# Routed-expert tiles: order of the vector engine's work on h, size of the weight pieces, place of one small matmul group

**Profile.** The page is one execution under the profiler, slowest core; times in us unless marked ns, Lnnn a source line. Parts: engine busy times, 40 slices in busy tenths (PEclk is TensorE's granted clock), DMA queues, the critical chain, the costliest instruction groups (busy, mean ns, idle before and its releaser), DMA issues.

```text
span 1019.7 us, 17459 instructions
## 1 busy us (share of the span) xinstructions
PE 958.8 (94%) x5616; PEld 824.0 (81%) x5617; DVE 552.4 (54%) x1092; ACT 441.3 (43%) x756; POOL 142.6 (14%) x173
## 2 busy tenths in 40 slices
PE   6999999999999999999999989986999999989895
PEld 5888988888888888888888968864888777767673
DVE  3653464454464455455454695655444645576772
ACT  2764444444444444444444545333223333344550
POOL 3012001001001001001001002022221122111121
PEclk9999999999999999999999999998999999999997
DMA  8523211211211211211210024367444655687773
GB/s 326 191 99 126 73 42 43 71 34 53 72 40 45 70 36 52 70 38 50 65 35 17 32 67 150 105 188 267 144 132 130 190 168 186 187 258 246 241 241 108
DMA packets 80124, 119.41 MB, mean 117 GB/s; under 512 B 9775, under 2 KB 54959, under 8 KB 74417
## 3 DMA queue, kind: packets, MB, share of 16 engines
q1 hardware_dynamic: 70560, 70.21, 21.6%
q10 hardware_dynamic: 4608, 33.56, 9.3%
q0 software_dynamic: 4880, 14.69, 4.9%
HBM read 82.76 MB, written 13.89 MB: 95 GB/s over the span
## 4 chain that ended last, share of the span: by engine, by line
PE 64%; DMA 8%; DVE 8%; SPq 6%; issue 5%; ACT 4%; ACTq 3%; DVEq 1%; POOL 0%; POOLq 0%
PE ps L1428 24%; PE ps L1445 24%; SPq L458 5%; PE ps L1541 4%; PE ps L1526 4%; DMA GS<-arena 4%; PE ps L1341 3%; PE ps L1349 2%; DMA x_squares<-arena 2%; ACT W L726 2%; DVE ps L1156 2%; DVE W L1144 1%; PE ps L1366 1%; DMA arena<-w 1%; ACTq L767 1%
## 5 line engine op out<-in xcount | busy, mean ns | idle before, releaser
L1445 PE MATMUL ps<-W,GS 128*128 128x512 f32 x1152 | 281.6, 397 | 1.2 <-DVE GS L905 1.2
L1428 PE MATMUL ps<-XS,W 128*128 128x384 f32 x1536 | 279.3, 336 | 2.1 <-DVE XS L868 1.6
L1428 PEld LDWEIGHTS ps<-XS,W 128*128 128x128 f32 x1536 | 269.9, 188 | 8.1 <-DVE XS L868 1.8
L1445 PEld LDWEIGHTS ps<-W,GS 128*128 128x128 f32 x1152 | 213.6, 189 | 50.8 <-issue 3.1
L1541 PE MATMUL ps<-W,XS 128*128 (+1 forms) x696 | 174.7, 409 | 38.8 <-DVE XS L1163 38.7
L1541 PEld LDWEIGHTS ps<-W,XS 128*128 128x128 f32 x696 | 137.0, 199 | 74.0 <-issue 45.0
L901 DVE SCALAR_TENSOR_TENSOR arena<-ps,arena 128x384 f32<-128x384 f32 x128 | 71.2, 556 | 213.0 <-ACT arena L676 212.8
L1526 PE MATMUL ps<-W,XS 128*128 (+1 forms) x696 | 163.9, 390 | 0.8 <-DVE XS L1148 0.7
L672 ACT ACTIVATE arena<-ps 128x384 f32<-128x384 f32 x128 | 62.8, 491 | 228.2 <-PE ps L1428 193.6
L1526 PEld LDWEIGHTS ps<-W,XS 128*128 128x128 f32 x696 | 130.2, 188 | 28.9 <-issue 1.2
L916 DVE CUSTOM_DVE_ANT_0 arena<-arena 128x512 bf16<-128x512 f32 x168 | 116.3, 731 | 0.0
(11 more groups left out here) (166 smaller groups left out, 581.6 us busy)
## 6 DMA issues: line engine op xcount, KB each, us to landing
arena<-w ACTq DMA_DIRECT2D x32, 1024.0 KB, 6.4
GS<-arena SPq DMA_DIRECT2D x232, 64.0 KB, 2.8
x_squares<-arena SPq DMA_DIRECT2D x120, 64.0 KB, 2.4
arena<-kT SPq DMA_DIRECT2D x24, 256.0 KB, 3.0
arena<-qT SPq DMA_DIRECT2D x24, 256.0 KB, 3.3
arena<-v SPq DMA_DIRECT2D x24, 256.0 KB, 4.1
arena<-k SPq DMA_DIRECT2D x24, 256.0 KB, 4.4
x_rows<-arena SPq DMA_DIRECT2D x24, 256.0 KB, 4.7
```

The costliest lines, as they stand in the source:

```text
L1428: last = pe.matmul(ps_h[g % 2], w_in_s[a][:, g // 4, k_, (g % 4) * P:(g % 4 + 1) * P], xs[half][b][:, k_, :], start=(k_ == 0 and a + b == ...
L1445: last = pe.matmul(ps_x[s], GS[:, g % 2, a, s * P:(s + 1) * P], w_out_s[b][:, g, :], start=(g == 0 and a + b == 0), stop=(g == GF - 1 and ...
```

**Timings so far.**

- median of 3 runs: 1022.05 us (1020.28 to 1025.19)
- the profiled execution: 1021.45 us, span 1019.7 us
- PE, PE weight load, DVE, ACT busy: 94%, 81%, 54%, 43% of the span
- 520 to 560 us (dense block): PE busy 40.00 of 40.00 us
- 600 to 640 us (dense block ends, expert tiles begin): PE busy 33.83 of 40.00 us, granted clock 0.91
- 680 to 720 us (first four expert tiles): PE busy 29.50 of 40.00 us, granted clock 0.83
- 760 to 880 us (expert tiles): PE busy 38.98, 37.92, 37.98 of 40.00 us
- 880 to 1000 us (expert tiles): PE busy 35.04, 34.91, 35.37 of 40.00 us; DMA share 0.78 to 0.82
- weight halves split after the first expert's: 28 (14 refills), 2288 ns mean on DVE
- weight loads on ACT's queue: 32 of 1024 KB, median 6.4 us from issue to landing
- the queue of these loads (q10): 4608 packets, 33.56 MB, 9.3% of 16 engines' span
- SP's queue (q1): 70560 packets, 70.21 MB, 21.6% of 16 engines' span

**Computes.**

```python
# attention, per head:  state = gamma * state + k_t v_t^T ;  y_t = scale * q_t state
x = np.ascontiguousarray(attn_out.transpose(0, 2, 1, 3)).reshape(3072, 512)
h = x @ w_in                                            # 512 -> 2048
x = (np.maximum(h, 0) + np.log1p(np.exp(-np.abs(h)))) @ w_out
logits = x @ w_gate                                     # 8 experts
expert_idx = np.argmax(logits, axis=1)
gate_w = softmax(logits)[np.arange(N), expert_idx]
for e in range(8):
    mask = expert_idx == e
    h = np.maximum(x[mask] @ w1[e], 0.0)                # 512 -> 1024
    out[mask] = gate_w[mask, None] * (h @ w2[e])        # 1024 -> 512
```

**Change tried.** Three things. (1) On DVE, `h_transposed(t)` followed by `h_low(t)` (transpose half 0, transpose half 1, low part 0, low part 1) becomes `h_turned(t)`: transpose half 0, low part 0, transpose half 1, low part 1. (2) w1 and w2 lie in DRAM as `[E, 8, P, 512]`; a 1024 KB load of half a weight is made of 512 pieces of 2 KB, where it was 128 pieces of 8 KB. (3) `slots_early`, 18 matmuls of the routing, stands one strip later on PE, and `early_indices`, which reads their result, at g = 13 on DVE, where it was at 12.

```diff
-EXP_AT, RANK_AT, SLOTS_AT = 3, 5, 11
+EXP_AT, RANK_AT, SLOTS_AT = 3, 5, 12
...
+        def half_of(w, p, e):
+            return w[bass.ds(e, 1), 4 * p:4 * p + 4].rearrange("o c p f -> p (o c) f")
+        def pieces(a):
+            return a.rearrange("p (c f) -> p c f", f=WP)        # WP = 512
...
-                    act.dma_start(raw_w[:, cols], src[bass.ds(e, 1), :, cols].rearrange("o p n -> (o p) n")
-                                  ).then_inc(loaded[p], 16)
+                    act.dma_start(pieces(raw_w[:, cols]), half_of(src, p, e)).then_inc(loaded[p], 16)
...
-                elif g == 12:
+                elif g == 13:
                     early_indices()
...
-            def h_transposed(t):
+            def h_turned(t):
                 for n in range(2):
                     dve.wait_ge(s_hq[n], 16 * QT * t + 16 * QT)
                     ...
                     dve.transpose(ps_th[n].rearrange("p (k i a) -> p a k i", a=QT, i=QL),
                                   h_q[n].rearrange("p (a k l) -> p a k l", a=QT, l=QL)).then_inc(s_th, 1)
-
-            def h_low(t):
-                for n in range(2):
-                    dve.wait_ge(s_thi, 2 * t + n + 1)
-                    cols = slice(n * 512, (n + 1) * 512)
-                    dve.tensor_tensor(th[1][:, cols], ps_th[n], th[0][:, cols].bitcast(F32),
-                                      ALU.subtract).then_inc(s_tlo, 1)
+                    h_low(t, n)
+
+            def h_low(t, n):
+                dve.wait_ge(s_thi, 2 * t + n + 1)
+                cols = slice(n * 512, (n + 1) * 512)
+                dve.tensor_tensor(th[1][:, cols], ps_th[n], th[0][:, cols].bitcast(F32),
+                                  ALU.subtract).then_inc(s_tlo, 1)
...
-                h_transposed(j + 1)
-                h_low(j + 1)
+                h_turned(j + 1)
                 scale_y(j, q, sc)
```

More of the change, by code:

```diff
@@ L55 @@
 HALF = KD * FE
+WP = 512
 SHIFT = P.bit_length() - 1
@@ L415, in weight_half @@
             def weight_half(which, p, e):
-                return (w1, w2)[which][bass.ds(e, 1), :, p * HALF // 2:(p + 1) * HALF // 2].rearrange("o p n -> (o p) n")
+                return half_of((w1, w2)[which], p, e)
             def first_weights():
@@ L427, in first_weights @@
                         sp.wait_ge(s_w1, n - 1)
-                    sp.dma_start(stage[n % 2], weight_half(n // 2, n % 2, e0)).then_inc(s_r0[n % 2], 16)
+                    sp.dma_start(pieces(stage[n % 2]), weight_half(n // 2, n % 2, e0)).then_inc(s_r0[n % 2], 16)
             def one(i, half, attend, first):
@@ L1252, in _ @@
             choose(EC, NCH, late, late_wide)
-            h_transposed(0)
-            h_low(0)
+            h_turned(0)
             gate_parts(EC, NCH, late[2], late_wide[0], 2)
@@ L1258, in _ @@
             late_indices()
-            h_transposed(1)
-            h_low(1)
+            h_turned(1)
             steering()
@@ L1265, in _ @@
             slot_gates()
-            h_transposed(2)
-            h_low(2)
+            h_turned(2)
             tile_x_transposed(4, 0, 2)
@@ L1288, in tile @@
                 refill(j + 1, 0, after)
-                h_transposed(j + 1)
-                h_low(j + 1)
+                h_turned(j + 1)
                 scale_y(j, q, sc)
-            h_transposed(TA - 1)
-            h_low(TA - 1)
+            h_turned(TA - 1)
             scale_y(2, 0, 16)
@@ L1302, in _ @@
             refill(TA, 0, flag)
-            h_transposed(TA)
-            h_low(TA)
+            h_turned(TA)
             scale_y(TA - 1, 1, 16)
@@ L1656 @@
         "w_gate_k": np.ascontiguousarray(moe2_w_gate.reshape(KD, P, E).transpose(1, 0, 2)).reshape(P, KD * E),
-        "w1": np.ascontiguousarray(moe2_w1.reshape(E, QT, KD, QL, FE).transpose(0, 1, 3, 2, 4)).reshape(E, P, HALF),
-        "w2": np.ascontiguousarray(moe2_w2.reshape(E, 2, QT, KD, QL, D).transpose(0, 2, 4, 1, 3, 5)).reshape(E, P, HALF),
+        "w1": np.ascontiguousarray(moe2_w1.reshape(E, QT, KD, QL, FE).transpose(0, 1, 3, 2, 4)
+                                   .reshape(E, P, HALF // WP, WP).transpose(0, 2, 1, 3)),
+        "w2": np.ascontiguousarray(moe2_w2.reshape(E, 2, QT, KD, QL, D).transpose(0, 2, 4, 1, 3, 5)
+                                   .reshape(E, P, HALF // WP, WP).transpose(0, 2, 1, 3)),
         "table": constants(),
```

**Outcome.** The kernel now needs 1.2% more time.

| | before | after |
|---|---|---|
| median | 1021.16 us (1019.88 to 1025.19, 4 runs) | 1034.07 us (1033.09 to 1035.2, 4 runs) |
| ratio | | 1.012, 95% interval 1.0088 to 1.0152 |
| span of the profiled execution | 1019.7 us | 1033.4 us |

The change makes the kernel 12.9 us slower. Lines have moved: in the profile after, L1164 is the transpose of h (L1156 before), L1171 its low part (L1163), L754 ACT's high part (L745), L1178 the scaling of y (L1170), L1079 the transpose of x (L1071), L741 ACT's high part of x (L732), L747 the relu (L738), L1152 the low part of a weight half (L1144), L1543 the second product (L1541).

A forecast was written before the change was run, and what follows sets the result against it. PE bounds the dense stage, the loop through DVE and ACT the refill tiles, h-transfer latency the start and end. Terms 15 - 19 - 2 = -6 us gave 1016 us, range 1004 to 1028 us.

The forecast's parts named there:

- The order, 15 us: Turning h half by half on DVE: +1.4 us per refill tile, some 11 of 14 refills in the steady loop, +15 us.
- the first low part comes no sooner: In refill tiles, the new DVE order was not to make the first low part of h ready any earlier.
- The pieces, -19 us: Weight loads in 2 KB pieces spare small transfers the wait behind 8 KB packets: about -19 us, load time unchanged.
- 5 to 6 us in the start: The h transfer of 9.23 us in the start should lose 5 to 6 us.
- 6 us in the x transfers: Late x transfers, like the one of 6.88 us, should together lose 6 us of DVE's waits.
- 5 us at the end: The last h transfer, of 5.79 us, with the earlier first low part should give 5 us.
- perhaps 2 us at the first gather: The first gather should gain perhaps 2 us from the smaller packets.
- The early slots, -2 us: PE's 4.8 us wait for the early slots' lanes goes, but the first expert tile's indices come no sooner: -2 us.
- The other side: Transfers gain little where DVE, 1.4 us later, is the limit: 15 us paid, 7 back, 1030 us; slower had 0.22.

**Why the prediction was wrong.**

I predicted 1016 us, faster, from three terms: 15 us paid for the new order, 19 us won by the 2 KB pieces, 2 us won by the early slots. The kernel became 12.9 us slower, and the main cause is the new order: put alone into the kernel before, it cost 14.6 us (1036.43 against 1021.82 us, ratio 1.0152, 1.0114 to 1.0189). Turned half by half, DVE stands 0.66 us for ACT's copy of each half, where the second transpose used to cover the first copy. In a tile that refills a weight, the way from the first transpose of h to the next transpose of x grew from 3.72 to 5.12 us, and PE, which waits for DVE there, gets each such tile later: the eight last refill periods take 114.74 us in the whole change, 105.01 before.

**The order, 15 us: right, in size and reason.** 1.4 us in each of some 11 tiles were forecast. With the order alone the eleven periods between the twelve refills of the loop grew by 4.3 us (98.84 against 94.57, the first three) and 9.6 us (114.66 against 105.01, the other eight), 1.27 us each; where it is less than 1.4, the later DVE met less of the waits for x transfers (7.4 us from 716 us on before, 1.2 us with the order alone). It was also right that the first low part comes no sooner: in the tile compared PE starts 2.23 us after the first transpose in both. That the delay goes through DVE and not through ACT's relu, which comes 1.4 us later too, rests on four things: in all twelve refill tiles of the loop, before and after, DVE begins the transpose of h the moment the refill is done, so that nothing waits there for the relu; ACT still waits 0.49 us for DVE's next transpose; two more scalings on DVE in the old order lengthened the period by 0.47 us when they lengthened the way on DVE by 0.47 us; and in eight kernels the period was that way plus 8.9 to 9.1 us. No run made the relu alone as late as the new order does: copies put on ACT moved it by 0.2 us only. By the rows it would be the next limit, since it ends at 924.81 us where DVE's transpose of x ends at 925.18 us.

**The pieces, -19 us: this step failed.** "The 2 KB pieces take from the small transfers the wait behind 8 KB packets" was to give 5 to 6 us in the start, 6 us in the x transfers, 5 us at the end and perhaps 2 us at the first gather. The pieces alone gave 0.7 us, ratio 0.9992 (0.9968 to 1.0015), which leaves room for 3 us at most and not for 19. Two errors lie in it. The first is the size of the saving: the packets became as small as I reckoned (9.8% of 16 engines' 1033.4 us over 16896 packets is 0.096 us each), but most small transfers did not get shorter by it. I had priced two single transfers of one trace, and their length changes between runs with the same pieces: over four traces with 8 KB pieces and the old order the long h transfer of the start took 5.57 to 9.23 us and the last one 3.11 to 5.79. With 2 KB pieces alone they took 6.48 and 3.11 us; in the whole change the last one took 6.74. Only the x transfers gained: DVE's waits for them were 3.7 us with the pieces alone, 6.7 to 10.6 in three traces with 8 KB pieces in which DVE came no later. So by these traces the wait behind one large packet was not most of what a small transfer loses beside a weight load; what else it loses there stays open. The Trainium skill, "DMA: Bandwidth & Descriptors", section "Queues, rings and completion order", says that a DMA engine goes round its queues by whole packets, each of several descriptors; with that, cutting the pieces need not shorten the turn as much as I thought. No row here shows the turns themselves.

The second error is where the gain would land: I added up latencies as if nothing waited behind them. With the pieces alone DVE's wait for h fell by 10.1 us (58.0 to 47.9) and its wait for ACT's copy of x rose by 9.7 us (17.6 to 27.3), because in the tiles without a refill PE is full and its products come every 10.88 us in any case. In the refill tiles DVE's way set the period (13.11 us, 13.13 before). In the start the latency is on the path, as I had it: in a trace with 8 KB pieces, of a kernel with DVE work added only in the loop, where the h transfer happened to take 5.57 us instead of 9.23, the refill ahead of the loop was done 2.2 us sooner (708.5 us, 710.8 before). But with the 2 KB pieces that transfer landed only 1.3 us sooner than before, and the x transfer behind it, for which DVE then stood 3.70 us, took that back.

**The early slots, -2 us: right, and too small.** Alone they gave 3.7 us (ratio 0.9972, 0.9947 to 0.9997). I counted only 2 of the 4.8 us that PE stood there, because the first expert tile's indices come no sooner. They don't, but that tile did not hang on them: it hung on the end of the dense block and the last piece of the first expert's weights. With the group moved alone DVE began that piece at 630.79 us, 634.36 before, and the first expert matmul came at 633.74 us, 637.30 before.

**The other side** was named: transfers that gain little because DVE is the limit, 1030 us. The time was near the 1034 us measured. Its reason was half of it: the pieces bring nothing measurable with the old order either, so it is not the later DVE that took their gain.

The three parts measured one by one sum to 14.6 - 0.7 - 3.7 = 10.2 us; together they cost 12.9 us, 9.0 to 15.5 us by the interval, so no interaction is shown.

**What to carry to other kernels.**

When two engines hand halves of a tile back and forth, issue both of the first engine's operations ahead of the two that need the other engine's answer: the second hides the answer to the first (here 0.66 us per half, 1.4 us per tile). "Finish one half sooner" is worth something only where that half's result is late; check the time from the first operation to the consumer's start, which here was 2.23 us in either order.

A shorter DMA counts only where the wait that ends last is on that DMA. Before adding up saved latencies, ask for each what the next wait behind it is; here PE's own pace or the loop through DVE took them. And before a single DMA's length is given a price, look at the same DMA in other runs of kernels that don't change it: here it was 5.57 us in one and 9.23 in another.

**What was not expected of the hardware.**

DVE's and ACT's queues need time between tiles, to read the steering values, and it hides under work already queued. In the kernel before, DVE's queue works on these loads from 914.18 to 915.58 us, and the scaling of y runs until 915.29. The same boundary showed as 0.40 us of idle time behind the 0.74 us scaling and as 1.11 us without it; 1.40 us of DVE work added to such a tile cost 0.85 us, and 1.18 us of added ACT work put the next ACT operation only 0.2 us later.

Weight loads in 2 KB pieces moved nearly as fast as in pieces of 8 KB: in an engine's busy time, on average 0.096 us for 1986 bytes (33.56 MB over 16896 packets) against 0.329 us for 7283 bytes, 20.7 and 22.1 GB/s. The median load took 6.7 us from issue to landing in the whole change, 6.3 with the pieces alone and 6.4 before, and its issue on ACT 0.38 us, 0.34 before.
